# Gated linear attention with two expert layers on one core: 48-row transfers, the first expert weights on two queues, and the low parts of w_out by tile

## The chip, the cores and the metric

The kernel runs on one core of a Trainium2 chip. The time is the device time of one execution in microseconds (us). TensorE is PE in the profile, VectorE DVE, ScalarE ACT, GpSimd POOL, SyncE SP; PEld are TensorE's weight loads and SPq is the queue from which SyncE issues its DMAs.

## What is computed

Three stages run one after another on float32 data.

```
attention, B=4, H=8, S=768, D=40, for each t:
    m_new = max(f[t] + m, i[t]);  f_stab = exp(f[t] + m - m_new);  i_stab = exp(i[t] - m_new)
    C = f_stab * C + i_stab * outer(v[t], k[t]);   n = f_stab * n + i_stab * k[t]
    y[t] = sigmoid(o[t]) * (C @ q[t]) / max(|n . q[t]|, 1)
x = y as 3072 tokens x 320
experts, 8 of them with 4 slots each, F1=1024:
    logits = x @ phi;  slot_input = softmax(logits over tokens).T @ x
    slot_out[e] = relu(slot_input[e] @ w1[e]) @ w2[e];   x = softmax(logits over slots) @ slot_out
feed-forward, F2=2048:
    out = relu(x @ w_in)**2 @ w_out
```

## The kernel before

**Attention.** The 768 positions of each of the 4 batches are cut into NC = 6 chunks of L = 128, which makes 24 steps (b, c). Keys and queries of four heads stand one above the other in partitions 0 to 39 and 64 to 103 (`DP * r`, r = 0 or 1) of `qk_in`. A step has: `decay`, two matmuls over 10 rows of `row_x` and `row_y` that give the logarithms of the decay (L768); ACT's exponential (L587) and POOL's mask (L532); `score`, 16 matmuls of keys with queries (L779); DVE's product of both (L1134); `attend`, 16 matmuls with the carried state and the faded queries (L793) and 16 with the values (L800); `add_state` (L815); and turning, routing logits and gating of the step before. POOL fades the queries (`scale_q`, L525) with `fade_b`, which holds a row of fades broadcast over 40 partitions. In batches 1 to 3 the routing of the batch before (`rb`) is mixed in: in its step c=2 DVE works out combine weights and then copies `disp_cols` (L1223), and PE's `add_state` of the next step waits for that copy, since both use one PSUM bank (`side_use`, L894).

**Loads.** SP issues every DMA, in an order written out by hand, and waits on semaphores until a buffer is free. At step n it issues, for step n+3: two `row_x` pieces (L375), two fade rows (L384), two halves of `qk_in` (L359), `kv_in` (L366), and `o_in` for n+2 (L352). From step 1 to 16 it adds one 512 KB part of the first expert weights `w1_a` (L394) and after every second one 256 KB of `w1_b` (L398); at step 17 it loads all of `w2` of expert 0 (1280 KB, L401). Every load of qk has 2 transfers of 40 rows of 4 KB, every load of fades 2 transfers of 40 rows of four 512 B pieces.

**Start.** DVE scans the gates (`m_run`, `log_f`, `cum`), POOL works out `log_i` (L540), DVE `src` (L1301), and high and low parts of `cum` and `src` are made by ACT and DVE. SP copies them to `row_x` and `row_y` in 8 small transfers (`direct_cum`, `direct_src`, L414 and L419); PE's first `decay` waits for all of them. Then SP stores fades, cum and src in HBM (L433 to L435), loads qk, kv and o of later steps and phi (L440, L441), waits for all three stores and loads fades of steps (0,1) to (0,3). PE fills its waits with `stay_awake`, one 128x256 matmul per count that the profile shows as two records: 11 of them ahead of the first `decay`, 3 after the second. `add_state(0, 0)` waits for phi (L916).

**After attention.** PE computes the slots, the first expert matmuls (L992, L997), the second (L1012), and the product of the slots' outputs with w_in. The feed-forward runs in 6 blocks of 512 tokens with 16 tiles f each: a hidden tile (L1078), ACT's relu and square (L724, L729), DVE's split of the square in a high and a low part (L1387, L1389), and `out_tile` with 12 matmuls (L1090 to L1092) over `wo_hi` and `wo_lo`. w_out is loaded in 4 parts of 4 tiles; in the first block DVE splits parts 0 and 1 (L1371, L1373), ACT makes the high parts of 2 and 3 (L712) and POOL their low parts (L564), each in one instruction of 1280 columns.

## Time and profile before

| | us |
|---|---|
| median of 3 runs (lowest, highest) | 428.08 (426.44, 430.01) |
| the profiled execution, its own time | 429.25 |
| span of the profiled execution | 427.5 |
| PE busy | 389.8 (91%) |
| DVE, ACT, POOL busy | 242.3, 215.8, 84.3 |
| mean granted TensorE clock | 0.944 |

The span runs from the first to the last instruction on the engines; the profiled execution's own time has 1.75 us more around it. A share of busy time is a mean over stages with different limits.

### The profile page before, as it was taken

The numbers are of one execution on the slowest core, as the hardware profiler recorded it, in microseconds if no ns is written. First come the engines' busy times: TensorE is split into PE (matmuls) and PEld (weight loads), VectorE is DVE, ScalarE is ACT, GpSimd is POOL, SyncE is SP. The second block draws the span as 40 slices with busy tenths as digits, with TensorE's granted clock in tenths as the row PEclk, the third lists the DMA queues.
The fourth block names the chain that finished last, engine by engine and source line by source line (L and its number), as shares of the span: only waits on it lengthen the run. The fifth ranks groups of instructions, "written<-read, shape, count | busy, mean of one in ns | idle before, by whom it ended". The sixth has DMA issues, their size and how long they took to land.

```text
span 427.5 us, 9483 instructions
## 1 busy us (share of the span) xinstructions
PE 389.8 (91%) x3488; PEld 326.4 (76%) x3488; DVE 242.3 (57%) x544; ACT 215.8 (50%) x423; POOL 84.3 (20%) x102
## 2 busy tenths in 40 slices
PE   3899988679979869989994999999999999999996
PEld 2587766457766657743554999999999999999996
DVE  7649546352686377543049456556656556556553
ACT  3346534434445544511136366566666666666653
POOL 4456322433434437100006000000000000000000
PEclk9879968895889999999999799999999999999999
DMA  5368989989879975798940000100100100100001
GB/s 172 93 181 272 251 218 196 238 210 249 220 241 240 256 214 175 243 364 259 326 138 2 1 0 2 64 0 8 55 0 15 46 0 24 38 0 32 30 2 61
DMA packets 34387, 54.86 MB, mean 128 GB/s; under 512 B 2992, under 2 KB 26224, under 8 KB 34032
## 3 DMA queue, kind: packets, MB, share of 16 engines
q1 hardware_dynamic: 34352, 54.38, 44.4%
q8 instruction: 23, 0.38, 0.4%
q14 instruction: 12, 0.10, 0.1%
HBM read 49.86 MB, written 4.42 MB: 127 GB/s over the span
## 4 chain that ended last, share of the span: by engine, by line
PE 71%; DVE 8%; DMA 8%; SPq 8%; issue 2%; ACT 1%; POOL 1%; DVEq 0%
PE heads_banks L1090 7%; PE heads_banks L1091 7%; PE heads_banks L1092 7%; PE high_banks L1090 7%; PE high_banks L1092 7%; PE high_banks L1091 7%; DMA row_x<-cum_scratch 5%; PE low_banks L1078 5%; PE heads_banks L800 4%; PE low_banks L779 4%; DMA qk_in<-in_qk 3%; PE low_banks L1012 2%; PE heads_banks L936 2%; SPq L352 2%; PE heads_banks L793 2%
## 5 line engine op out<-in xcount | busy, mean ns | idle before, releaser
L724 ACT ACTIVATE relu_h<-low_banks 128x512 f32<-128x512 f32 x96 | 57.5, 599 | 71.2 <-PE low_banks L1078 70.6
L1387 DVE CAST sq_hi<-sq_h 128x512 fp32r<-128x512 f32 x96 | 43.7, 455 | 72.6 <-ACT sq_h L729 72.1
L1389 DVE TENSOR_TENSOR sq_lo<-sq_h,sq_hi 128x512 fp32r<-128x512 f32 x96 | 66.5, 692 | 3.3
L1090 PE MATMUL heads_banks<-wo_hi,sq_hi 128*128 128x320 f32 x192 | 60.0, 312 | 5.5 <-DVE sq_lo L1389 5.5
L729 ACT ACTIVATE sq_h<-relu_h 128x512 f32<-128x512 f32 x96 | 60.6, 632 | 3.0
L1091 PE MATMUL heads_banks<-wo_lo,sq_hi 128*128 128x320 f32 x192 | 59.9, 312 | 0.0
L1090 PE MATMUL high_banks<-wo_hi,sq_hi 128*128 128x320 f32 x192 | 59.9, 312 | 0.0
L1092 PE MATMUL heads_banks<-wo_hi,sq_lo 128*128 128x320 f32 x192 | 59.9, 312 | 0.0
L1091 PE MATMUL high_banks<-wo_lo,sq_hi 128*128 128x320 f32 x192 | 59.7, 311 | 0.0
L1092 PE MATMUL high_banks<-wo_hi,sq_lo 128*128 128x320 f32 x192 | 59.7, 311 | 0.0
L1134 DVE TENSOR_TENSOR att_w<-low_banks,att_w 128x512 f32<-128x512 f32 x48 | 30.9, 686 | 43.0 <-POOL att_w L532 23.6
L587 ACT ACTIVATE att_w<-low_banks 128x512 f32<-128x512 f32 x48 | 26.1, 595 | 36.3 <-PE low_banks L768 36.3
L1090 PEld LDWEIGHTS heads_banks<-wo_hi,sq_hi 128*128 128x128 f32 x192 | 36.6, 191 | 6.8 <-DVE sq_lo L1389 5.8
L779 PE MATMUL low_banks<-qk_in 40*128 40x128 f32 x384 | 31.9, 311 | 10.1 <-DMA qk_in<-in_qk 10.1
L1091 PEld LDWEIGHTS heads_banks<-wo_lo,sq_hi 128*128 128x128 f32 x192 | 36.6, 191 | 3.9
L779 PEld LDWEIGHTS low_banks<-qk_in 40*128 40x128 f32 x384 | 26.9, 210 | 15.2 <-DMA qk_in<-in_qk 10.8
L1078 PE MATMUL low_banks<-combT,sw_parts 128*128 (+1 forms) x96 | 38.0, 399 | 0.0
L1092 PEld LDWEIGHTS heads_banks<-wo_hi,sq_lo 128*128 128x128 f32 x192 | 36.6, 191 | 0.0
L1090 PEld LDWEIGHTS high_banks<-wo_hi,sq_hi 128*128 128x128 f32 x192 | 36.5, 190 | 0.0
L1091 PEld LDWEIGHTS high_banks<-wo_lo,sq_hi 128*128 128x128 f32 x192 | 36.5, 190 | 0.0
L1092 PEld LDWEIGHTS high_banks<-wo_hi,sq_lo 128*128 128x128 f32 x192 | 36.4, 189 | 0.0
L532 POOL TENSOR_SCALAR_AFFINE_SELECT att_w<-att_w 128x512 f32<-128x512 f32 x48 | 30.5, 659 | 10.5 <-ACT att_w L587 10.5
(170 smaller groups left out, 560.5 us busy)
## 6 DMA issues: line engine op xcount, KB each, us to landing
w_sb<-in_w SPq DMA_DIRECT2D x8, 1280.0 KB, 13.0
w_a<-in_w SPq DMA_DIRECT2D x16, 512.0 KB, 9.0
qk_in<-in_qk SPq DMA_DIRECT2D x48, 160.0 KB
kv_in<-in_kv SPq DMA_DIRECT2D x24, 320.0 KB, 10.9
o_in<-in_o_gate SPq DMA_DIRECT2D x24, 160.0 KB, 10.9
fade_b<-fade_scratch SPq DMA_DIRECT2D x40, 80.0 KB
out<-out_sb SPq DMA_DIRECT2D x5, 640.0 KB, 3.2
wo_raw<-in_w_out SPq DMA_DIRECT2D x4, 640.0 KB, 13.9
```

Of the source, the lines that this page charges most:

```text
L532: pool.affine_select(out=tile, in_=tile, compare_op=ALU.is_ge, fill=0.0, base=0, pattern=[[0, HP], [1, L]], channel_multiplier=-1).then_in ...
L587: act.activation(att_w[:, c % 2, HP * r:HP * (r + 1)], decay_bank[r][:, :].rearrange("p (h t) -> p h t", h=HP), ACT.Exp)\
L724: act.activation(relu_h[:, slot], bank[slot][:, :], ACT.Relu).then_inc(relu_done, 1)
L729: act.activation(sq_h[:, slot], relu_h[:, slot], ACT.Square).then_inc(sq_done, 1)
L779: mm = pe.matmul(score_bank[r][:, L * j:L * (j + 1)], qk_in[rows, s, 1, j], qk_in[rows, s, 0, j], start=True, stop=True)
L1078: pe.matmul(bank[slot][:, :], sw_parts[:, P * f:P * (f + 1)], combT[:, bass.ds(TB * tb, TB)], start=True, stop=True).then_inc(h_done, 1)
L1090: pe.matmul(o, sq_hi[:, slot, cols], wo_hi[:, f], start=f == 0, stop=False)
L1091: pe.matmul(o, sq_hi[:, slot, cols], wo_lo[:, f], start=False, stop=False)
L1092: mm = pe.matmul(o, sq_lo[:, slot, cols], wo_hi[:, f], start=False, stop=f == NF - 1)
L1134: ins = dve.tensor_tensor(tile, score_bank[r][:, :].rearrange("p (h t) -> p h t", h=HP), tile, ALU.mult)
L1387: dve.tensor_copy(sq_hi[:, slot], sq_h[:, slot]).then_inc(hi_done, 1)
L1389: dve.tensor_tensor(sq_lo[:, slot], sq_h[:, slot], sq_hi[:, slot].bitcast(F32), ALU.subtract).then_inc(lo_done, 1)
```

## The change

Loads: `load_qk` moves 48 rows per transfer instead of 40. The first covers rows 0 to 47 into partitions 0 to 47, the second rows 32 to 79 into partitions 56 to 103, so that the rows at the seam are moved twice, to partitions that no matmul of the scores reads. A fade transfer broadcasts one 2 KB row over 48 partitions; the fades' copy in HBM is laid out by batch and chunk and stored batch by batch. All of `w1_b` and the `w1_a` of experts 6 and 7 are issued by ACT at the very beginning (four transfers of 1 MB); the other 12 parts of `w1_a` are issued by SP at two steps in three, and at steps 3, 6, 9 and 12 a quarter of expert 0's w2.

Start: `log_i` is DVE's; `direct_cum` uses one transfer for both halves; two of the four `direct_src` are issued by ACT; fades of batch 0 are stored earlier, and fades of (0,1) loaded ahead of the remaining stores; fewer `stay_awake`.

w_out: ACT raises tiles 4 to 15 one at a time in the first block, DVE makes their low parts one at a time, POOL none.

```diff
+WIDE = 48
+W1_EARLY = 6
-            f_plus_m = sb("f_plus_m", [NS, S], stack=own)
+            f_plus_m = src
-        fade_dram = nc.dram_tensor("fade_scratch", [NS, S], F32, kind="Internal").ap()
+        fade_dram = nc.dram_tensor("fade_scratch", [B, NC, H * L], F32, kind="Internal").ap()
-        W1_PARTS = [(e, k) for e in range(E) for k in range(2)]
+        W1_PARTS = [(e, k) for e in range(W1_EARLY) for k in range(2)]
...
+        def direct_src(eng, k, r):
+            eng.dma_start(row_y[QUAD * r + k:QUAD * r + H:2, 0].bitcast(F32), src_parts[HP * r:HP * (r + 1), k].bitcast(F32))\
+                .then_inc(rows_direct, 16)
...
-                for r in range(2):
-                    sp.dma_start(qk_in[DP * r:DP * r + D, s], qk[b, c, r]).then_inc(qk_loaded[s], 16)
+                rows = qk[b, c].rearrange("r d k h t -> (r d) k h t")
+                sp.dma_start(qk_in[0:WIDE, s], rows[0:WIDE]).then_inc(qk_loaded[s], 16)
+                sp.dma_start(qk_in[DP + D - WIDE:DP + D, s], rows[2 * D - WIDE:2 * D]).then_inc(qk_loaded[s], 16)
...
-                    rows = fade_dram[H * b + HP * r:H * b + HP * (r + 1), L * c:L * (c + 1)]
-                    sp.dma_start(fade_b[DP * r:DP * r + D, s], rows.unsqueeze(0).broadcast_to([D, HP, L]))\
+                    row = fade_dram[b, c:c + 1, HP * L * r:HP * L * (r + 1)]
+                    sp.dma_start(fade_b[DP * r:DP * r + WIDE, s].rearrange("p h t -> p (h t)"), row.broadcast_to([WIDE, HP * L]))\
...
+            def store_fades(b):
+                to = fade_dram[b].rearrange("c (h t) -> h c t", h=H)
+                sp.dma_start(to, fade[H * b:H * (b + 1), :].rearrange("h (c t) -> h c t", t=L)).then_inc(rows_stored, 16)
...
+            def load_w2_first(i):
+                part = w2[0, 2 * P * i:2 * P * (i + 1)].rearrange("(k p) n -> p k n", p=P)
+                sp.dma_start(w2_sb[:, 0, 2 * i:2 * (i + 1)], part).then_inc(w2_loaded[0], 16)
...
             def direct_cum(k):
+                to = row_x[H + k:QUAD + H + k + 1:QUAD].rearrange("r j s t -> r j (s t)")
+                sp.dma_start(to.bitcast(F32), cum_parts[0:H, k, 0:ROW_RING * L].bitcast(F32)).then_inc(rows_direct, 16)
...
             direct_cum(1)
+            sp.wait_ge(gate_act, A_FADE)
+            store_fades(0)
             sp.wait_ge(gate_act, A_SRC)
-            direct_src(0)
+            direct_src(sp, 0, 0)
             sp.wait_ge(gate_vec, G_SRCLO)
-            direct_src(1)
-            sp.wait_ge(gate_act, A_FADE)
-            sp.dma_start(fade_dram, fade[:, :]).then_inc(rows_stored, 16)
+            direct_src(sp, 1, 0)
+            sp.wait_ge(rows_stored, 16)
+            sp.wait_ge(cleared, 5)
+            load_fades(0, 1)
+            for b in range(1, B):
+                store_fades(b)
...
-            sp.wait_ge(rows_stored, 48)
-            sp.wait_ge(cleared, 5)
-            load_fades(0, 1)
+            sp.wait_ge(rows_stored, 16 * (B + 2))
             load_fades(0, 2)
             load_fades(0, 3)
             sp.wait_ge(keyw_turned, 1)
-            sp.wait_ge(rows_direct, 128)
+            sp.wait_ge(rows_direct, 96)
...
-                if 0 <= n - W1_FIRST_STEP < 2 * E:
-                    load_w1_main(*W1_PARTS[n - W1_FIRST_STEP])
-                    if (n - W1_FIRST_STEP) % 2 == 1:
-                        load_w1_rest((n - W1_FIRST_STEP) // 2)
-                if n == W1_FIRST_STEP + 2 * E:
-                    load_w2(0)
+                turn, third = n // 3, n % 3
+                if third > 0 and 2 * turn + third - 1 < len(W1_PARTS):
+                    load_w1_main(*W1_PARTS[2 * turn + third - 1])
+                if third == 0 and 0 < turn <= KF1 // 2:
+                    load_w2_first(turn - 1)
...
-            pool.wait_ge(gate_vec, G_LOGF)
-            pool.tensor_tensor(log_i[:, :], i_in[:, :], m_run[:, 1:1 + S], ALU.subtract).then_inc(log_i_ready, 1)
...
             act.preload_act_table(ACT.Exp)
+            for g in range(2):
+                rest = w1[4 * g:4 * (g + 1), 2 * P:DM].rearrange("e p n -> p e n")
+                act.dma_start(w1_b[DP * g:DP * g + DM_LAST], rest).then_inc(w1_loaded, 16)
+            for e in range(W1_EARLY, E):
+                act.dma_start(w1_a[:, e], w1[e, 0:2 * P].rearrange("(k p) n -> p k n", p=P)).then_inc(w1_loaded, 16)
...
+            act.activation(fade[:, :], cum[:, :], ACT.Exp).then_inc(gate_act, 1)
             act.wait_ge(gate_vec, G_SRC)
             act.activation(src_parts[:, 0], src[:, :], ACT.Copy).then_inc(gate_act, 1)
+            act.wait_ge(rows_fixed, 1)
+            act.wait_ge(gate_act, A_SRC)
+            direct_src(act, 0, 1)
             act.wait_ge(rows_fixed, 2)
             copy_v(0, 0)
-            act.activation(fade[:, :], cum[:, :], ACT.Exp).then_inc(gate_act, 1)
+            act.wait_ge(gate_vec, G_SRCLO)
+            direct_src(act, 1, 1)
...
-                    if isinstance(tb, int) and tb == 0 and f in (1, 3):
-                        raise_w_out((f + 3) // 2)
+                    if isinstance(tb, int) and tb == 0 and f + WO_PART < NF:
+                        raise_w_out(f + WO_PART)
...
                 if (b, c) == (0, 0):
-                    stay_awake(3)
+                    stay_awake(1)
...
-            stay_awake(11)
+            stay_awake(9)
...
-                    if first and f % WO_PART == 0:
-                        part = f // WO_PART
-                        pe.wait_ge(wo_ready[part // 2], part % 2 + 1)
+                    if first and (f == 0 or f >= WO_PART):
+                        pe.wait_ge(wo_ready, max(f - WO_PART + 2, 1))
...
+            dve.tensor_tensor(log_i[:, :], i_in[:, :], m_run[:, 1:1 + S], ALU.subtract).then_inc(log_i_ready, 1)
...
+            def lower_w_out(f):
+                dve.wait_ge(wo_hi_ready[1], f - WO_PART + 1)
+                dve.tensor_tensor(wo_lo[:, f], wo_raw[:, f], wo_hi[:, f].bitcast(F32), ALU.subtract).then_inc(wo_ready, 1)
...
-                    if isinstance(tb, int) and tb == 0 and f == 1:
-                        split_w_out(1)
+                    if isinstance(tb, int) and tb == 0 and f + WO_PART < NF:
+                        lower_w_out(f + WO_PART)
```

## Rows read from the trace of the kernel before

**Rows 1.** Windows: engines' busy us (instructions), granted clock, DMA share, GB/s

```profile
0.00:24.00 24.00, 14.60 (x60) 10.71 (x62) 14.98 (x31) 9.34 (x12) 11.71 (x18) 0.90 0.51 142
80.00:100.00 20.00, 17.69 (x212) 12.68 (x214) 7.30 (x24) 9.02 (x22) 7.40 (x10) 0.85 0.91 232
179.00:190.00 11.00, 10.04 (x73) 6.49 (x71) 4.97 (x22) 3.21 (x11) 0.00 (x0) 1.00 1.07 368
```

**Rows 2.** The page's count of DMA packets by size

```profile
DMA packets 34387, 54.86 MB, mean 128 GB/s; under 512 B 2992, under 2 KB 26224, under 8 KB 34032
```

**Rows 3.** Waits of PE between 24 and 179 us: total, times, longest

```profile
PE low_banks L768 <- DMA row_x<-cum_scratch: 8.9, 7, 2.8
PE high_banks L815 <- DVE disp_cols L1223: 2.3, 1, 2.3
```

**Rows 4.** Timeline of PE in attention: start, us, line, idle before and releaser

```profile
54.16 1.09 PE L800 MATMUL heads_banks<-att_w,v_one 128*64 128x128 f32 x16
...
112.97 1.09 PE L800 MATMUL heads_banks<-att_w,v_one 128*64 128x128 f32 x16
...
125.99 1.97 PE L800 MATMUL heads_banks<-att_w,v_one 128*64 128x128 f32 x16
...
134.08 1.09 PE L800 MATMUL heads_banks<-att_w,v_one 128*64 128x128 f32 x16
...
144.31 1.09 PE L800 MATMUL heads_banks<-att_w,v_one 128*64 128x128 f32 x16
145.99 1.16 PE L779 MATMUL low_banks<-qk_in 40*128 40x128 f32 x16 [0.58 <-DMA qk_in<-in_qk]
...
150.55 0.56 PE L768 MATMUL low_banks<-row_x,row_y 10*128 10x512 f32 x2 [0.45 <-DMA row_x<-cum_scratch]
...
151.64 1.09 PE L800 MATMUL heads_banks<-att_w,v_one 128*64 128x128 f32 x16
...
173.14 1.09 PE L800 MATMUL heads_banks<-att_w,v_one 128*64 128x128 f32 x16
...
177.25 1.09 PE L800 MATMUL heads_banks<-att_w,v_one 128*64 128x128 f32 x16
```

**Rows 5.** Timeline of the start, POOL, SP's queue and PE

```profile
7.58 3.04 POOL L540 TENSOR_TENSOR log_i<-i_in,m_run 32x768 f32<-32x768 f32 x1 [4.79 <-DVE log_f L1295]
...
17.82 0.50 PE L768 MATMUL low_banks<-row_x,row_y 10*128 10x512 f32 x2 [2.06 <-DMA row_y<-src_parts]
...
20.54 0.56 SPq L441 DMA_DIRECT2D phi_sb<-in_phi  x1
...
23.83 1.98 PE L800 MATMUL heads_banks<-att_w,v_one 128*64 128x128 f32 x16
...
25.59 0.72 PE L815 MATMUL high_banks<-v_one,k_w 128*64 128x41 f32 x16
```

**Rows 6.** Costliest groups of the feed-forward: count | busy us, mean ns | idle before

```profile
L724 ACT ACTIVATE relu_h<-low_banks 128x512 f32<-128x512 f32 x96 | 57.5, 599 | 71.2 <-PE low_banks L1078 70.6
L1387 DVE CAST sq_hi<-sq_h 128x512 fp32r<-128x512 f32 x96 | 43.7, 455 | 72.6 <-ACT sq_h L729 72.1
L1389 DVE TENSOR_TENSOR sq_lo<-sq_h,sq_hi 128x512 fp32r<-128x512 f32 x96 | 66.5, 692 | 3.3
```

**Rows 7.** Timeline of the feed-forward's first block, DVE and PE

```profile
215.21 1.49 DVE L1373 TENSOR_TENSOR wo_lo<-wo_raw,wo_hi 128x1280 fp32r<-128x1280 f32 x1
...
227.19 4.14 DVE L1373 TENSOR_TENSOR wo_lo<-wo_raw,wo_hi 128x1280 fp32r<-128x1280 f32 x1
...
229.24 0.40 PE L1078 MATMUL low_banks<-combT,sw_parts 128*128 128x512 f32 x1
235.13 0.63 PE L1090 MATMUL heads_banks<-wo_hi,sq_hi 128*128 128x320 f32 x1 [5.50 <-DVE sq_lo L1389]
...
241.56 0.40 PE L1078 MATMUL low_banks<-combT,sw_parts 128*128 128x512 f32 x1
243.54 0.40 PE L1078 MATMUL low_banks<-combT,sw_parts 128*128 128x512 f32 x1
```

More of the change, by code:

```diff
@@ L140, in build_program @@
             qk_in = sb("qk_in", [P, 3, 2, HP, L], stack=own)
-            row_x = sb("row_x", [QUAD + H + 2, HP, ROW_RING, L], F32R, stack=own)
-            row_y = sb("row_y", [QUAD + H + 2, 2, S], F32R, stack=own)
+            row_x = sb("row_x", [2 * QUAD, HP, ROW_RING, L], F32R, stack=own)
+            row_y = sb("row_y", [2 * QUAD, 2, S], F32R, stack=own)
             k_w = sb("k_w", [P, 2, H, DP], stack=own)
@@ L296, in build_program @@
         wo_hi_ready = [sem(f"wo_hi_ready{i}") for i in range(2)]
-        wo_ready = [sem(f"wo_ready{i}") for i in range(2)]
+        wo_ready = sem("wo_ready")
         h_done = sem("h_done")
@@ L309, in build_program @@
         G_START, G_M, G_FM, G_LOGF, G_CUM, G_SRC, G_CUMLO, G_SRCLO, G_KEYW = range(1, 10)
-        A_CUM, A_SRC, A_FADE, A_KEYW = range(1, 5)
+        A_CUM, A_FADE, A_SRC, A_KEYW = range(1, 5)
         decay_bank, score_bank = bank[0:2], bank[2:4]
@@ L411, in direct_cum @@
             def direct_cum(k):
-                for r in range(2):
-                    p0 = QUAD * r + H + k
-                    sp.dma_start(row_x[p0:p0 + 1].rearrange("o j s t -> o j (s t)").bitcast(F32),
-                                 cum_parts[HP * r:HP * (r + 1), k, 0:ROW_RING * L].bitcast(F32)).then_inc(rows_direct, 16)
-            def direct_src(k):
-                for r in range(2):
-                    sp.dma_start(row_y[QUAD * r + k:QUAD * r + H:2, 0].bitcast(F32), src_parts[HP * r:HP * (r + 1), k].bitcast(F32))\
-                        .then_inc(rows_direct, 16)
+                to = row_x[H + k:QUAD + H + k + 1:QUAD].rearrange("r j s t -> r j (s t)")
+                sp.dma_start(to.bitcast(F32), cum_parts[0:H, k, 0:ROW_RING * L].bitcast(F32)).then_inc(rows_direct, 16)
             sp.wait_ge(rows_one_hot, 1)
@@ L559, in _ @@
                 mask(b, c)
-            for i in range(NF // WO_PART // 2, NF // WO_PART):
-                fs = slice(i * WO_PART, (i + 1) * WO_PART)
-                pool.wait_ge(wo_hi_ready[1], i - NF // WO_PART // 2 + 1)
-                pool.tensor_tensor(wo_lo[:, fs], wo_raw[:, fs], wo_hi[:, fs].bitcast(F32), ALU.subtract)\
-                    .then_inc(wo_ready[1], 1)
         @block.scalar
```

32 lines of the change are left out of this document (12 added, 20 removed).

## The prediction

> **What bounds the kernel now.** I read the windows first [rows 1]; behind the stretch and its length they give the busy time of PE, PEld, DVE, ACT and POOL, then granted clock, DMA share and GB/s. In the attention stage (80 to 100 us stands for it) PE is busy 17.7 of 20 us, the DMA engines have a share of 0.91 and move only 232 GB/s, and the clock is 0.85, a mix of the two levels 2.4 and 1.2 GHz. Between 179 and 190 us, where only 128-row transfers of w2 run, they move 368 GB/s. So in attention they are occupied without carrying what they can. The waits [rows 3] say how that reaches PE: between 24 and 179 us `decay` waits 8.9 us for `row_x`, 7 times. These are tiny transfers, late because they stand behind the big ones. The timeline [rows 4] shows the price of a wait beyond its length: after the 2.3 us that PE waited for `disp_cols`, the 16 matmuls of L800 at 125.99 take 1.97 us instead of 1.09. The clock is halved behind such gaps and a DMA gap costs twice.
>
> The packet count tells why the share is high [rows 2]. 2992 packets are under 512 B. phi's 128 B rows are 320 of them. The remaining 2672 come out exactly if each transfer leaves one small packet on every engine it uses and uses as many of the 16 as divide its rows: qk (48 transfers of 40 rows) and fades (40 of 40) on 10 engines each, 880 packets; every transfer of 128, 64 or 32 rows on 16; those of 8, 4 and 2 rows on as many. With 16 engines for qk and fades the count would be 528 higher. So I take it that 10 engines carry all of these two streams. The Trainium skill (DMA: Bandwidth & Descriptors, "Why a DMA increments its semaphore by 16 and not by 1") states this as a rule: the largest count up to 16 that divides the slowest dimension of both sides, each used engine adding to the semaphore at its end. By that rule the trace agrees, 2992 to the packet, and 48 rows would use 16.
>
> After attention PE is busy nearly throughout, but for one gap in the first feed-forward block: 5.50 us up to 235.13 [rows 7]. The rest of the feed-forward is PE's own time.
>
> **Part 1, 48 rows and the spread of weights.** KB per step on each of the ten engines before: qk 320/10 = 32, fades 160/10 x 5/6 = 13, kv 20, o 10, w1_a 32, w1_b 8, together 115; on the other six 70. The twelve steps from 54.16 to 144.31 took 7.51 us each [rows 4], so the ten moved 15.3 KB/us. In the stretch of 368 GB/s an engine moves 23.0. After: qk 384/16 = 24, fades 192/16 x 5/6 = 10, kv 20, o 10, and per step two thirds of a w1_a part and a third of a w2 quarter, (64 + 20)/3 = 28; together 92 on all 16. That takes 4.0 us at 23.0 and 6.0 us at 15.3. The fades also go from 320 pieces of 512 B a step to 96 of 2 KB. PE's own step without DMA waits is some 6.3 us with routing (below) and 5.1 us in batch 0 (23.83 to 54.16, six steps [rows 4, 5]). With routing the loads are under PE's time at either rate; in batch 0 only at the better one.
>
> What PE's time is when the waits go, by differences of L800's starts [rows 4]. First step of a batch: 151.64 - 144.31 = 7.33, less the waits of 0.58 and 0.45, 6.30. The other five steps are taken from batch 2, which shows no DMA wait there: 144.31 - 112.97 = 31.34. A batch: 37.64. Last batch, to its last L800: 6.30 + (134.08 - 112.97) + (177.25 - 173.14) = 31.52. From 54.16 that makes 2 x 37.64 + 31.52 = 106.8 instead of 123.1, a gain of 16.3 us. It includes in each batch the wait that is late next: PE's `add_state` for DVE's `disp_cols`, which batch 2 shows at 2.3 us; the DMA gaps gave DVE time for it in batches 1 and 3. Without it a batch loses 2.3 plus what the half clock cost behind it, about 0.9 twice (as L800's 1.97 against 1.09) and more in smaller pieces; 3.8 in all, 11.4 for three batches. The gain lies between 16.3 and 27.7 if the DMA waits vanish, and at 0 if they stay. I take 18, near the end that a row shows. The w2 of expert 0 in quarters removes one 1280 KB transfer in front of batch 3's row pieces; that is in these numbers. The remaining w2 loads are released by the end of attention as before and shift with it. Batch 0 I leave unchanged.
>
> **Part 2, the start.** POOL's `log_i` of 3.04 us [rows 5] becomes DVE's, in its own order; `src` starts a few tenths earlier. Two instead of four issues for cum and two of `direct_src` on ACT save SP four issues of 0.56 (L441's): row_y could land about 1.3 us sooner, near 16.5. Against that, ACT's two pieces stand in its queue behind 4.2 MB of w1. With SP's 1.9 MB of first loads, 6.1 MB take 16.6 us at 368 GB/s, so from about 2.5 us they land near 19, a little over 1 us later than the 17.82 of before. From there L800 of (0,0) followed after 6.0 us; two `stay_awake` less take off about 1.9: 4.1, so it starts at 20.6 to 23.1. Then PE waits for phi in front of L815. SP's issue of phi (20.54 before, landed by 25.59 at the latest) has the same work ahead: four issues saved, three fade stores and two fade loads moved ahead of it, plus the wait for the first store. So I put its issue a few tenths earlier at best, and L815 near 24.8 instead of 25.59: 0.8 gained, whatever the row pieces do between 16.5 and 20. Without the cover of phi, every us of row_y after 20 costs a us. ACT's four issues (2.2 us at 0.56) lie ahead of its copy to `row_x`, which is wanted only once cum is ready, after 7.58. Were each to block until its MB has moved (11.4 us), cum's high part would be some 5 us late; bounds of this part: 2 gained to 10 lost, and I take 0.8, the row of phi being the one that binds. The Trainium skill (DMA: Bandwidth & Descriptors, "Queues, rings and completion order") says that each issuer has one ring per DMA engine, consumed in order, and that the engines take turns between rings; by it ACT's pieces do wait behind w1 and SP's do not. No row of before has a DMA of ACT.
>
> **Part 3, w_out.** Before, DVE's second low part ran beside POOL's and took 4.14 us instead of 1.49, the sq_hi behind it waited, and PE stood still [rows 7]. The hidden tile after 229.24 and the one after it came at 238.49 and 241.56; at the period of 1.98 (243.54 - 241.56) the second was due at 229.24 + 3.96 = 233.20. That is 8.4 us lost, 5.5 as a gap and 2.9 at half clock. After: DVE has per tile 0.455 + 0.692 [rows 6] + a quarter of 1.49, 0.37: 1.52. ACT has two of 0.60 (the square costed like the relu) + at most 0.43: 1.63. Both are under PE's 1.98, so PE hides all 12 tiles; uncovered each would cost 0.4, 4.8 in all. POOL has nothing left there, so that the slow form of the low part goes. Bounds 4 to 8.4 gained; I take 8.4.
>
> **Sum.** 18 + 0.8 + 8.4 = 27.2. The span goes from 427.5 to 400.3, the profiled execution's own time from 429.25 to 402.1. The median of before is 1.2 lower than that execution; from it, 428.1 - 27.2 = 401.
>
> **Rivals.**
> *Clean attention*: the `disp_cols` wait stays small, since DVE's part is short when POOL isn't beside it. For it: batch 3 hides it entirely; against it: batch 2. 27.7 instead of 18: 392.
> *Half of the DMA waits stay*: batch 0 starts with the backlog of 4.2 MB and needs the better rate, and small `row_x` pieces still stand behind large ones on the same queue. For it: 6.0 us a step at 15.3 KB/us against 5.1. Gain of attention 9 instead of 18: 410.
> *No relief*: the DMAs are bound by bytes on the memory's side, not by ten engines, so that 48 rows only add 20% to two streams. For it: 232 GB/s at a share of 0.91; against it: 368 later, and the packet count. Gains of start and w_out alone: 419.
> *Slower*: transfers at the start get no more than the 142 GB/s of the first 24 us [rows 1], and ACT's row_y lies behind 6.1 MB: 43 us, landing at 45.5, L815 near 51, 25.5 lost. Such a rate would also leave attention bound by bytes, where 1472 instead of 1573 KB a step give 8; w_out gives 8.4. 428.1 + 25.5 - 8 - 8.4 = 437. With attention's gain gone it decides from a rate of some 230 GB/s down (row_y at 29), with it from 135. Against it: 142 is demand, since the share was only 0.51.
>
> **How the numbers follow.** Forecast 0.49, clean 0.15, half 0.23, no relief 0.09, slower 0.04. The forecast's own range is 397 to 405. From 391 to 414 the first three are held with what the start may lose; the last two are left out. Measurement of this kernel tells about 1% (4.3 us) from no change. All cases but the last are faster by more: 0.94; 0.02 for a mixture that lands within 1%; 0.04 slower.
>
> **What would show it.** Packets under 512 B: up, since 16 engines each take part in qk and fades. DMA share in attention lower at higher GB/s; waits of L768 for `row_x` below 2 us in all; L800's steps at 5 to 8 us; waits of L815 for `disp_cols` in two or three batches. L815 of (0,0) at 24.8, behind phi. In the feed-forward's first block no PE gap over 0.5 us and wo_lo on DVE at 0.4 us x12. It is wrong if L768 still waits over 6 us, if the first decay comes after 20, or if DVE's wait moves more than 4 us into any batch.

## The result and the profile after

The changed kernel takes 419.35 us (median of 10 runs, 416.18 to 422.82), the kernel before 428.17 on the same chips (10 runs, 424.19 to 432.83): a ratio of 0.9817 [0.9766, 0.9867]. It is faster, by 1.8% (the interval leaves out 1, and reaches across 2%) where 401 us would have been 6.3%, and 419.35 lies outside the range of 391 to 414.

Three stretches of the profiled execution say where the forecast failed. The first ends where the values' `attend` of step (1,0) starts, the second where the last one starts, the third is the rest of the span. The starts are rows of the timeline.

| us | to (1,0) | (1,0) to last | rest | span |
|---|---|---|---|---|
| before | 54.2 | 123.1 | 250.2 | 427.5 |
| forecast | 53.4 | 105.1 | 241.8 | 400.3 |
| after | 72.1 | 108.5 | 241.9 | 422.6 |

```profile
72.14 1.09 PE L807 MATMUL heads_banks<-att_w,v_one 128*64 128x128 f32 x16
...
180.66 1.09 PE L807 MATMUL heads_banks<-att_w,v_one 128*64 128x128 f32 x16
```

These two rows of the timeline of after answer to 54.16 and 177.25 of [rows 4]; `attend` is L807 here, `decay` L775, `score` L786, `add_state` L822. The start lost 18.7 us against the forecast, attention 3.4, the rest 0.1. This execution's own time is 424.35, 5.0 above the median, so the table holds more of the shortfall (22.3) than the medians do (18.4).

The windows of after, in the columns of [rows 1]:

```profile
0.00:24.00 24.00, 6.65 (x28) 5.57 (x29) 14.29 (x29) 6.92 (x7) 4.87 (x11) 1.00 0.94 237
24.00:40.00 16.00, 9.89 (x73) 7.29 (x72) 2.09 (x5) 3.57 (x8) 5.00 (x7) 0.81 0.77 201
40.00:60.00 20.00, 20.00 (x217) 15.64 (x217) 14.29 (x31) 8.46 (x20) 10.15 (x13) 0.64 0.62 187
60.00:80.00 20.00, 18.83 (x282) 14.37 (x282) 14.42 (x38) 11.37 (x28) 10.60 (x14) 1.00 1.06 243
80.00:100.00 20.00, 17.68 (x256) 12.97 (x255) 16.44 (x45) 10.23 (x27) 9.59 (x12) 1.00 1.06 254
222.00:239.00 17.00, 16.98 (x104) 14.87 (x101) 11.62 (x23) 12.59 (x24) 0.00 (x0) 1.00 0.01 5
```

PE is busy 6.65 us of the first 24 where it was busy 14.60; from 24 to 60 the clock is at its lower level of 1.2 GHz for much of the time, and a PE that is busy 20 of 20 us at a clock of 0.64 does little work. At 80 to 100 us the DMA share is higher than before, 1.06 against 0.91, with hardly more moved, 254 GB/s against 232. The forecast wanted a lower share at a higher rate. In the last row no gap is left.

The timeline of the start of after, ACT, SP's queue and PE; the line numbers of copies and issues are those of the changed kernel:

```profile
7.96 1.80 DVE L1297 TENSOR_TENSOR_SCAN m_run<-f_in,m_run,i_in 32x768 f32<-32x768 f32 x1 [4.13 <-DMA i_in<-in_i_gate]
...
10.19 1.91 ACT L647 ACTIVATE row_x<-att_w 40x2048 fp32r<-40x2048 f32 x1 [8.10 <-DMA att_w<-in_head_rows]
...
16.31 1.41 ACTq L333 DMA_DIRECT2D row_y<-src_parts  x1
16.91 0.43 SPq L395 DMA_DIRECT2D fade_scratch<-fade  x1
...
17.35 2.08 PE L786 MATMUL low_banks<-qk_in 40*128 40x128 f32 x16 [17.35 <-DMA qk_in<-in_qk]
17.39 1.32 SPq L333 DMA_DIRECT2D row_y<-src_parts  x2
...
19.82 0.47 ACT L592 ACTIVATE v_one<-kv_in 128x320 f32<-128x320 f32 x1 [3.60 <-DMA kv_in<-in_kv]
19.84 0.64 ACTq L333 DMA_DIRECT2D row_y<-src_parts  x1
...
27.66 0.79 SPq L390 DMA_DIRECT2D fade_b<-fade_scratch  x2
28.05 0.18 PEld L775 LDWEIGHTS low_banks<-row_x,row_y 10*128 10x128 f32 x2 [2.84 <-DMA row_y<-src_parts]
...
33.08 0.56 SPq L449 DMA_DIRECT2D phi_sb<-in_phi  x1
...
36.98 0.85 PE L822 MATMUL high_banks<-v_one,k_w 128*64 128x41 f32 x16 [3.67 <-issue]
```

Every small first load is late: the gates at 7.96, the heads at 10.19, qk at 17.35, kv at 19.82, and ACT's last `row_y` piece stands behind that kv. SP issued the store of the fades at 16.91 and then its `row_y` pieces, and got past its wait for the store only at 27.66, so 9 us went by before it could issue anything more. Phi, for which `add_state(0, 0)` waits, was therefore issued at 33.08 instead of 20.54; from its issue to its landing it took 3.8 us in both kernels. The first `decay` starts at 28.05 instead of 17.82 and `add_state(0, 0)` at 36.98 instead of 25.59 [rows 5].

PE's waits of after between 20 and 179 us, against [rows 3]:

```profile
PE high_banks L822 <- issue: 3.7, 1, 3.7
PE low_banks L775 <- DMA row_x<-cum_scratch: 3.5, 2, 2.0
PE high_banks L822 <- DVE disp_cols L1229: 3.5, 2, 2.0
PE low_banks L775 <- DMA row_y<-src_parts: 2.4, 1, 2.4
```

The wait for `row_x` fell from 8.9 us to 3.5, and that for `disp_cols` now comes in two batches. DMA time of the first 24 us by queue (packets, MB, share of 16 engines; q10 is ACT's), and the page's packet count:

```profile
q10 hardware_dynamic: 1010, 3.94, 66.9%
q1 hardware_dynamic: 777, 1.74, 26.7%
```

```profile
DMA packets 30904, 57.09 MB, mean 135 GB/s; under 512 B 3444, under 2 KB 20468, under 8 KB 30548
```

In the feed-forward's first block the low parts of w_out sit between DVE's splits of the square, one each:

```profile
230.54 0.43 DVE L1394 CAST sq_hi<-sq_h 128x512 fp32r<-128x512 f32 x1
231.00 0.69 DVE L1396 TENSOR_TENSOR sq_lo<-sq_h,sq_hi 128x512 fp32r<-128x512 f32 x1
231.61 0.48 DVE L1383 TENSOR_TENSOR wo_lo<-wo_raw,wo_hi 128x320 fp32r<-128x320 f32 x1
232.39 0.43 DVE L1394 CAST sq_hi<-sq_h 128x512 fp32r<-128x512 f32 x1 [0.29 <-ACT sq_h L736]
```

Where [rows 7] has 4.14 us for one low part and 5.50 us of an idle PE, DVE has 0.48 per tile and waits for ACT.

### The profile page after: what moved, and what is told of

Read it like the earlier page. It is cut to its first block, busy times and chain, and to the rows that moved or that the text cites. A ratio compares the mean times of both kernels' runs of the same rounds, so it can differ in the third digit from the quotient of the medians.

```text
span 422.6 us, 9491 instructions
## 1 busy us (share of the span) xinstructions
PE 380.3 (90%) x3480; PEld 319.3 (76%) x3480; DVE 247.3 (59%) x555; ACT 217.7 (52%) x433; POOL 75.5 (18%) x99
## 2 busy tenths in 40 slices
DMA packets 30904, 57.09 MB, mean 135 GB/s; under 512 B 3444, under 2 KB 20468, under 8 KB 30548
## 4 chain that ended last, share of the span: by engine, by line
PE 75%; DMA 9%; DVE 6%; issue 4%; POOL 2%; ACT 1%; SPq 1%; POOLq 0%; DVEq 0%; ACTq 0%
PE heads_banks L1097 7%; PE high_banks L1099 7%; PE high_banks L1097 7%; PE high_banks L1098 7%; PE heads_banks L1098 7%; PE heads_banks L1099 7%; PE low_banks L1085 5%; PE heads_banks L807 5%; PE low_banks L786 4%; DMA row_x<-cum_scratch 4%; DMA kv_in<-in_kv 4%; PE low_banks L1019 2%; PE heads_banks L800 2%; PE high_banks L822 2%; DMA row_y<-src_parts 2%
## 5 line engine op out<-in xcount | busy, mean ns | idle before, releaser
L1394 DVE CAST sq_hi<-sq_h 128x512 fp32r<-128x512 f32 x96 | 41.0, 427 | 66.9 <-ACT sq_h L736 66.4
L1097 PE MATMUL high_banks<-wo_hi,sq_hi 128*128 128x320 f32 x192 | 59.3, 309 | 0.0
L1098 PE MATMUL high_banks<-wo_lo,sq_hi 128*128 128x320 f32 x192 | 59.3, 309 | 0.0
L1099 PE MATMUL high_banks<-wo_hi,sq_lo 128*128 128x320 f32 x192 | 59.3, 309 | 0.0
L1099 PE MATMUL heads_banks<-wo_hi,sq_lo 128*128 128x320 f32 x192 | 59.0, 308 | 0.0
L786 PE MATMUL low_banks<-qk_in 40*128 40x128 f32 x384 | 31.8, 309 | 17.4 <-DMA qk_in<-in_qk 17.4
L786 PEld LDWEIGHTS low_banks<-qk_in 40*128 40x128 f32 x384 | 26.8, 210 | 22.5 <-DMA qk_in<-in_qk 17.3
## 6 DMA issues: line engine op xcount, KB each, us to landing
kv_in<-in_kv SPq DMA_DIRECT2D x24, 320.0 KB, 11.8
```

The costliest lines, as they stand in the source:

```text
L786: mm = pe.matmul(score_bank[r][:, L * j:L * (j + 1)], qk_in[rows, s, 1, j], qk_in[rows, s, 0, j], start=True, stop=True)
L1097: pe.matmul(o, sq_hi[:, slot, cols], wo_hi[:, f], start=f == 0, stop=False)
L1098: pe.matmul(o, sq_hi[:, slot, cols], wo_lo[:, f], start=False, stop=False)
L1099: mm = pe.matmul(o, sq_lo[:, slot, cols], wo_hi[:, f], start=False, stop=f == NF - 1)
L1394: dve.tensor_copy(sq_hi[:, slot], sq_h[:, slot]).then_inc(hi_done, 1)
```

## The experiments

Each comparison is with the kernel before on the same chip. The stretches of all of them, as in the table above:

| kernel | to (1,0) | (1,0) to last | rest | median | ratio |
|---|---|---|---|---|---|
| e1_wout_only | 51.9 | 126.0 | 241.9 | 421.49 | 0.9849 [0.9804, 0.9894] |
| e2_late_w1 | 75.0 | 100.6 | 242.0 | 419.95 | 0.9808 [0.9755, 0.9860] |
| e3_w1_on_sp | 60.4 | 120.5 | 241.9 | 427.17 | 0.9966 [0.9910, 1.0022] |
| e4_rows40 | 72.1 | 97.1 | 242.0 | 413.06 | 0.9662 [0.9607, 0.9716] |
| e6_spread_w1 | 59.5 | 113.2 | 242.0 | 416.11 | 0.9654 [0.9587, 0.9721] |
| e7_rows48_only | 54.3 | 130.8 | 250.0 | 436.81 | 1.0147 [1.0080, 1.0214] |
| e8_sp_rows40 | 56.1 | 126.1 | 242.0 | 424.42 | 0.9854 [0.9781, 0.9927] |
| e9_rows32_8 | 68.7 | 106.6 | 241.9 | 422.43 | 0.9846 [0.9782, 0.9911] |
| e10_qk128 | 67.6 | 96.7 | 242.0 | 410.02 | 0.9557 [0.9491, 0.9623] |
| e11_after_rowx | 70.6 | 100.6 | 241.9 | 410.52 | 0.9569 [0.9516, 0.9621] |
| e12_best | 59.3 | 108.8 | 241.9 | 411.96 | 0.9609 [0.9551, 0.9666] |
| e13_w1b128 | 55.8 | 108.7 | 241.9 | 411.86 | 0.9627 [0.9555, 0.9699] |
| e14_both128 | 48.4 | 99.4 | 242.0 | 391.47 | 0.9111 [0.9046, 0.9177] |
| e15_both128_phi_late | 60.1 | 96.9 | 241.9 | 397.36 | 0.9231 [0.9166, 0.9297] |

The stretches are from one execution each. Two kernels with the same loads between (1,0) and the end of attention, the changed kernel and e2, differ there by 7.9 us; smaller differences of that column carry nothing here without the ratio beside them. The profiled executions lie between 3.7 us under (e13) and 5.0 over (the changed kernel) the medians of their kernels.

**The parts alone.** e1 is the kernel before with the change's w_out edits and nothing else.

```diff
-                    if isinstance(tb, int) and tb == 0 and f == 1:
-                        split_w_out(1)
+                    if isinstance(tb, int) and tb == 0 and f + WO_PART < NF:
+                        lower_w_out(f + WO_PART)
```

> The kernel before with the w_out part of the change alone. If the gap in the first feed-forward block and the half clock behind it are what this part removes, PE has no gap over 0.5 us there, DVE's wo_lo takes 0.4 us a tile, and the time falls by 8.4 us, ratio 0.980. If DVE's or ACT's additional 0.4 us a tile sets the pace of the block instead, the tiles take over 2.0 us each and the gain is 4 us or less, ratio 0.990 or above.

The rest of its span is 241.9 us, as in all kernels with this edit, against 250.2 before and 250.0 in e7. So this part gives 8.1 to 8.3 us; the medians of e1's chip differ by 7.3.

e1's ratio, 0.9849, is not told apart from the changed kernel's 0.9817: their intervals overlap. All that the change does ahead of the feed-forward adds up to nothing that these times can tell, and the runs below say what it is made of.

e7 is the kernel before with its qk and fade transfers at 48 rows and nothing else.

```diff
-                for r in range(2):
-                    sp.dma_start(qk_in[DP * r:DP * r + D, s], qk[b, c, r]).then_inc(qk_loaded[s], 16)
+                rows = qk[b, c].rearrange("r d k h t -> (r d) k h t")
+                sp.dma_start(qk_in[0:48, s], rows[0:48]).then_inc(qk_loaded[s], 16)
+                sp.dma_start(qk_in[DP + D - 48:DP + D, s], rows[2 * D - 48:2 * D]).then_inc(qk_loaded[s], 16)
```

> The kernel before with 48-row qk and fade transfers alone (the fades still in pieces of 512 B). The forecast's theory, ten engines bind and 16 relieve them: the stretch from (1,0) to the last L800 shrinks from 123 to 110 or less, time 415 or less. Theory after e4_rows40, 48 rows cost: DMA share above 1.0 in attention at no higher GB/s than before, the stretch 125 to 137, time 430 to 441, ratio above 1.005.

It is slower than the kernel before, by 1.5%. Its wait of PE for `row_x` between 20 and 179 us; SP's DMA queue between 60 and 140 us, e7's and then the kernel before's (packets, MB, share of 16 engines); and e7's packets by the page:

```profile
PE low_banks L769 <- DMA row_x<-cum_scratch: 11.8, 7, 2.8
```

```profile
q1 hardware_dynamic: 10496, 18.67, 106.6%
```

```profile
q1 hardware_dynamic: 9782, 18.15, 87.1%
```

```profile
DMA packets 36579, 57.09 MB, mean 131 GB/s; under 512 B 3520, under 2 KB 28032, under 8 KB 36224
```

3520 is 2992 + 528 to the packet, which by the prediction's count is qk and fades on all 16 engines. It doesn't help: 3% more bytes take a share of 1.07 instead of 0.87, and the waits for `row_x` grow from 8.9 to 11.8 us. Having read the count of engines rightly, the prediction drew the wrong thing from it.

e4 is the changed kernel with 40 rows again.

```diff
-                sp.dma_start(qk_in[0:WIDE, s], rows[0:WIDE]).then_inc(qk_loaded[s], 16)
-                sp.dma_start(qk_in[DP + D - WIDE:DP + D, s], rows[2 * D - WIDE:2 * D]).then_inc(qk_loaded[s], 16)
+                for r in range(2):
+                    sp.dma_start(qk_in[DP * r:DP * r + D, s], qk[b, c, r]).then_inc(qk_loaded[s], 16)
```

> The changed kernel with qk and fades moved as 40 rows again (the fades' rows still in one piece of 2 KB). Theory, the 48 rows make attention's gain of 14.6 us: the packets under 512 B fall by 528, the stretch from (1,0) to the last L807 is back at 118 to 123 us, and the time is 10 to 15 us above the changed kernel's, 429 to 434. Rival, the lighter weights in attention and the longer pieces of the fades make it: the stretch stays at 107 to 111 and the time at 418 to 421.

Its ratio of 0.9662 against 0.9817 makes the 48 rows cost 1.5% here too, with intervals that don't touch. Its 413.06 us lie below both of the times expected. Its DMA queue between 60 and 140 us moves more than after's at a lower share:

```profile
q1 hardware_dynamic: 9700, 20.45, 86.8%
```

```profile
q1 hardware_dynamic: 9282, 19.25, 105.3%
```

The first is e4, the second after. With no row for `row_x` among e4's waits, its stretch of 97.1 us is near PE's own time; so the gain of 14.6 us that after has in attention came in spite of the 48 rows, and there was more to have.

**Where the first expert weights go.** e3 is the changed kernel with w1 and expert 0's w2 issued by SP as in the kernel before (48 rows stay); e8 is e3 with 40 rows.

```diff
-            for g in range(2):
-                ...
-                act.dma_start(w1_b[DP * g:DP * g + DM_LAST], rest).then_inc(w1_loaded, 16)
+                if 0 <= n - 1 < 2 * E:
+                    load_w1_main(*W1_PARTS[n - 1])
+                    if (n - 1) % 2 == 1:
+                        load_w1_rest((n - 1) // 2)
```

> The changed kernel with all w1 parts and the whole w2 of expert 0 issued by SP in the attention steps, as before. Theory, 16 engines for qk and fades relieve attention by themselves: the start is that of e2_late_w1, and the loads are 104 KB a step and engine instead of 115 on ten, so the stretch from (1,0) to the last L807 takes 108 to 116 us instead of 123; time 404 to 412. Rival, the gain of attention came from the 4.2 MB taken out of it and the 48 rows do nothing: that stretch takes 121 us or more and the time is 417 to 420.

> The changed kernel with w1 and w2 of expert 0 issued by SP as before (as e3_w1_on_sp) and 40-row qk and fades. It differs from e3_w1_on_sp by the rows alone. Theory, 48 rows cost about as much here as beside the early weights (the stretch was 108.5 against 97.1): the stretch is 108 to 113 instead of 120.5, time 415 to 419. Rival, with all of w1 in attention the rows don't matter: 120 and 426 to 429. If it comes below e1_wout_only (421.5) by more than its start explains, the 2 KB pieces of the fades give that.

e3's timeline of PE at the start:

```profile
16.08 0.50 PE L775 MATMUL low_banks<-row_x,row_y 10*128 10x512 f32 x2 [1.00 <-DMA row_y<-src_parts]
...
24.52 1.08 PE L822 MATMUL high_banks<-v_one,k_w 128*64 128x41 f32 x16 [4.07 <-issue]
```

Without the 4.2 MB in front the first `decay` starts at 16.08, and `add_state(0, 0)` at 24.52, where the prediction put it (24.8); the profile names no releaser for this wait, and that it is phi follows from e14 and e15 below. The 4.2 MB therefore cost the start 12.0 us by the first `decay` and 11.7 by (1,0) (72.1 against 60.4). In attention, where SP issues them in e3, they cost about as much by the profile (120.5 us against 108.5) and more by the times: e3's 0.9966 against 0.9817 makes the early issue, with w2 in quarters, worth 1.5%, and at 40 rows e8's 0.9854 against e4's 0.9662 makes it worth 1.9%, with intervals apart both times. This gain and the 1.5% that the 48 rows cost cancel, and w_out's part is what is left. The other start edits and the fades' longer pieces give nothing that the times show: e8, which has them, stands at 0.9854 beside e1's 0.9849. e8's ratio is 1.1% under e3's, with intervals that overlap by 0.0017, while its stretch is the longer one (126.1, where 108 to 113 was expected); the profile doesn't show 40 rows to be better here.

e3 shows one thing more. Its `add_state(0, 0)` comes 1.1 us earlier than before, and yet (1,0) comes 6.3 us later (60.4 against 54.2); in e8 and e13, with `add_state` at 24.30 and 24.10, it is at 56.1 and 55.8. The three kernels with the old start, the one before, e1 and e7, lie at 51.9 to 54.3. In front of `add_state` PE stands for 4.07, 3.83 and 3.66 us, and between 24 and 40 us the granted clock is 0.50, 0.70 and 0.71, where the kernel before has 0.94.

e2 lets ACT issue its 4.2 MB later, behind the last exponential of the gates; e6 (with 40 rows) issues them one each in steps (0,1), (0,3), (0,5) and (1,1).

```diff
             act.activation(keyw[:, :], keyw_log[:, :], ACT.Exp).then_inc(gate_act, 1)
+            for g in range(2):
+                ...
+                act.dma_start(w1_b[DP * g:DP * g + DM_LAST], rest).then_inc(w1_loaded, 16)
```

> The changed kernel with ACT's four transfers of w1 issued behind its keyw exponential instead of at the very beginning. Theory: these 4.2 MB hold up the first gate, head-row, qk and kv loads of SP, and that alone makes the start late (L822 of step (0,0) at 37 instead of 25 us). Then m_run starts near 3.8 us, the first decay comes at 16 to 18, L822 at 24 to 26, and the time is 12 to 17 us below the changed kernel's: 402 to 407, ratio to before 0.94 to 0.95. Rival: the new order of the start itself (wait for the fade store, row_y from ACT) costs it; then the first decay stays past 20 and the time above 414. Second rival: the 4.2 MB only move the congestion into batch 0, where `decay` or `score` then wait over 5 us; 408 to 414.

> The changed kernel with 40-row qk and fades (as e4_rows40) and ACT's four 1 MB transfers of w1 issued one each in steps (0,1), (0,3), (0,5) and (1,1) instead of at the very beginning. Theory, the 4.2 MB cost nothing once they run beside batch 0, where the DMA share was 0.6, and everything at the start: first decay at 16, L822 of (0,0) at 24 to 25, (1,0) reached at 57 to 62 instead of 72, the stretch from there to the last L807 97 to 103; time 400 to 406, ratio to before 0.935 to 0.95. Rival, they are congestion wherever they are: `decay` and `score` wait over 5 us in batch 0 and 1 and the time stays above 409.

```profile
38.70 1.08 PE L822 MATMUL high_banks<-v_one,k_w 128*64 128x41 f32 x16 [16.09 <-issue]
```

In this row of e2's timeline PE stands 16 us for phi: the first `decay` is on time, at 16.13, and the small transfer of phi, on SP's queue, is late beside ACT's bulk all the same. It took 17.6 us from its issue at 20.9 to its landing, where it took 3.8 before. e6 gets to (1,0) at 59.5 and pays in attention, 113.2 us against e4's 97.1; its time is e4's. e11 (40 rows, the 4.2 MB behind ACT's copy to `row_x`) and e12 (phi issued among the first loads, the two w1_a there, the two w1_b in steps (0,1) and (0,3)) are two more places:

> e4_rows40 with ACT's four early transfers issued behind its copy to row_x, so that gates, head rows and constants come in alone. Theory, the start is late because its first small loads and, later, the row pieces and fade store stand among the 4.2 MB: m_run starts near 3.8 instead of 8, but the row pieces and fade store at 12 to 14 us meet the same backlog, so that the first decay gains 2 to 6 us; time 407 to 412 against 413. Rival, only the total amount ahead of the row pieces matters: first decay at 27 again, time 412 to 415.

> 40 rows; phi issued ahead of the row pieces; ACT issues 2.1 MB (w1_a of experts 6 and 7) behind its copy to row_x and the two w1_b transfers in steps (0,1) and (0,3). Theory, phi's place held L822 of (0,0) for 4 us after a start without early loads, and 2.1 MB fit between 6 and 13 us: first decay 16 to 18, L822 of (0,0) at 20 to 22, (1,0) reached at 56 to 60, then 97 to 108 us; time 398 to 408. Rival, w1_b beside batch 0 congests it as in e6_spread_w1: 410 to 416.

```profile
31.76 0.79 PE L774 MATMUL low_banks<-row_x,row_y 10*128 10x512 f32 x2 [15.79 <-DMA row_y<-src_parts]
```

e11 moves the late transfer to `row_y`, as this row of its timeline shows. All places at which ACT issues the same 4.2 MB, at 40 rows, give 410.5 to 416.1 us. Of the times that the expectations of e2, e6, e11 and e12 put first, only e11's was met, and its first `decay` was still later than e4's, not earlier. Where the 4.2 MB stand decides which small transfer is late, and little else.

**Engines or partitions.** If neither the number of engines nor the bytes explain the rate, the destination is left: a transfer of 40, 48 or 64 rows lies in partitions 0 to 63 or in 64 to 127, never in both halves. e9 has e4's bytes, but each qk transfer is split in 32 rows (16 engines) and 8 rows.

```diff
                 for r in range(2):
-                    sp.dma_start(qk_in[DP * r:DP * r + D, s], qk[b, c, r]).then_inc(qk_loaded[s], 16)
+                    sp.dma_start(qk_in[DP * r:DP * r + 32, s], qk[b, c, r, 0:32]).then_inc(qk_loaded[s], 16)
+                    sp.dma_start(qk_in[DP * r + 32:DP * r + D, s], qk[b, c, r, 32:D]).then_inc(qk_loaded[s], 16)
```

> The changed kernel with fades of 40 rows and each half of qk moved as 32 rows and 8 rows: the 32 rows take 16 engines with 2 rows each, with no byte more than 40 rows have. If 48 rows cost because qk occupies all 16 engines, so that nothing is left for the other loads, the stretch is near the changed kernel's 108.5 and the time 417 to 421. If they cost because of their 20% more bytes or of how three rows an engine fall, it is near that of e4_rows40: 97 to 101, 411 to 415.

```profile
q1 hardware_dynamic: 9274, 18.69, 96.3%
```

e9 loses what e4 gained, 0.9846 against 0.9662, without the added bytes of the 48 rows. It has more transfers than e4, whose own cost isn't separated here; but e7 loses with the number of transfers unchanged. What e7 and e9 have in common is that a half's rows are spread over 16 engines, so the loss is put down to that.

e10 is the changed kernel with fades at 40 rows and all of a chunk's qk as one transfer of 128 rows. For that qk lies in HBM with 24 rows of zeros behind each 40, so it moves 512 KB where 40 rows move 320.

```diff
+                sp.dma_start(qk_in[:, s], qk[b, c]).then_inc(qk_loaded[s], 16)
```

> The changed kernel with fades of 40 rows and qk as one 128-row transfer, its rows laid out in HBM with zeros for the 24 rows of each half that no matmul of the scores reads: 512 KB a load, all 16 engines. Theory, 16 engines that write into the partitions of one half at once get in each other's way, and rows spread over all partitions don't: packets in attention are short again although a load has 60% more bytes than 40 rows; attention's GB/s rise to 280 or more, the stretch from (1,0) to the last L807 is 96 to 104, time 410 to 416. Rival, what counts is engines times pieces, wherever they go: the stretch is 110 or more, above the changed kernel's 108.5, and the time 419 or more.

```profile
q1 hardware_dynamic: 10316, 23.65, 86.7%
```

At e4's share of the DMA engines (86.8%) it moves 23.65 MB, zeros included, in place of 20.45, and 192 KB more per step cost nothing: 410.02 us. PE's stretch is no shorter than e4's, 96.7, since the loads no longer bind it there; the gain is at the start.

e13 makes a pair with e8. Its w1_b lies in HBM by pairs of experts, e and e + 4, so that four transfers of 128 rows take the place of eight of 64, one after every fourth part of w1_a. Bytes and engines (64 and 128 rows both use 16) are the same; the number of w1_b's transfers is halved.

```diff
-                sp.dma_start(w1_b[p0:p0 + DM_LAST, e % 4], w1[e, 2 * P:DM, :]).then_inc(w1_loaded, 16)
+                sp.dma_start(w1_b[:, q], w1r[q]).then_inc(w1_loaded, 16)
```

> e8_sp_rows40 with w1_b laid out in HBM so that it comes as four 128-row transfers of 512 KB instead of eight 64-row ones of 256 KB, the same bytes. Theory, 64-row transfers occupy 16 engines at half rate: w1_b costs half the engine time, some 4 to 5 us of all 16, and attention, bound by its loads there, takes 114 to 121 us instead of 126; time 414 to 420 against 424. Rival, the rows of a transfer don't matter: 124 or more and 422 to 427.

e8's DMA queue between 60 and 140 us, then e13's:

```profile
q1 hardware_dynamic: 7671, 18.43, 88.7%
```

```profile
q1 hardware_dynamic: 9194, 20.91, 87.2%
```

The ratio falls from 0.9854 to 0.9627, with intervals apart, for 2.1 MB that are only laid out otherwise. That is 2.3%, some 10 us. The stretch falls by 17 us, from 126.1 to 108.7, but 5 of them are the two profiled executions, one above its median and one below.

That the number of transfers isn't the cause is supported by the start of the changed kernel, where ACT issues four of 1 MB each. Its two of w1_b, with 64 rows, landed 8.7 and 14.0 us after their issue; its two of w1_a, with 128 rows, followed, the last 23.0 us after its issue. From 2 to 14 us the DMA engines moved 214 GB/s at a share of 1.01, and from 16 to 24 us 318 GB/s at 1.02.

**Both together.** e14 is e3 (SP issues w1) with e10's qk, e13's w1_b, fades at 40 rows, and phi issued among the first loads; e15 is the same with phi where the change has it.

```diff
             load_o(0, 0)
+            sp.dma_start(phi_sb[:, 0:2], phi[0:2 * P, :].rearrange("(k p) s -> p k s", p=P)).then_inc(phi_loaded, 16)
+            sp.dma_start(phi_sb[0:DM_LAST, 2], phi[2 * P:DM, :]).then_inc(phi_loaded, 16)
```

> No early loads on ACT; qk as 128 rows as in e10_qk128, w1_b as 128 rows as in e13_w1b128, fades of 40 rows, all of w1 and w2 of expert 0 issued by SP in the steps, phi issued ahead of the row pieces. Theory, attention's DMA bound was made of transfers into part of the partitions, and the start's loss of what stands ahead of its small loads: first L805 at 19 to 20, L820 of (0,0) right behind it at 20 to 22, (1,0) reached at 50 to 53, the stretch to the last L805 96 to 102, time 391 to 399, ratio 0.91 to 0.93. Rival, the 4.2 MB more in attention bring its waits back all the same: the stretch is 106 or more and the time 401 or more.

> As e14_both128, with phi issued where the change has it, behind qk, kv and o of step (0,2) and (0,1). Theory, phi alone holds L820 of (0,0) until 24 to 25 us and the idle before it keeps the clock at its lower level for some 20 us: (1,0) is reached 3 to 5 us later than in e14_both128, time 3 to 5 us more. Rival, the start is set by PE's own work there: within 1.5 us of e14_both128.

Windows of e14:

```profile
24.00:40.00 16.00, 15.40 (x248) 11.89 (x241) 14.24 (x35) 9.51 (x24) 10.56 (x12) 1.00 0.98 335
...
100.00:120.00 20.00, 18.21 (x265) 13.56 (x267) 13.27 (x40) 10.26 (x25) 9.89 (x12) 1.00 1.02 362
```

Its PE at the start, and e15's:

```profile
16.10 0.49 PE L772 MATMUL low_banks<-row_x,row_y 10*128 10x512 f32 x2
...
20.30 0.61 PE L819 MATMUL high_banks<-v_one,k_w 128*64 128x41 f32 x16
```

```profile
24.93 1.08 PE L819 MATMUL high_banks<-v_one,k_w 128*64 128x41 f32 x16 [4.48 <-issue]
...
31.79 1.97 PE L804 MATMUL heads_banks<-att_w,v_one 128*64 128x128 f32 x16
...
40.19 1.96 PE L804 MATMUL heads_banks<-att_w,v_one 128*64 128x128 f32 x16
```

391.47 us, 8.9% under the kernel before, with 335 and 362 GB/s moved in these windows, zeros included. Early phi is worth 5.9 us of the medians (397.36 against 391.47), more than the 3 to 5 expected: a 4.48 us gap, and behind it `attend` at 1.97 us instead of 1.09, the lower level of the clock, until past 40 us.

## Why the prediction missed

**Packets and engines.** Right. 2992 + 528 = 3520 is e7's count. The changed kernel has 3444, 76 fewer: its w1 comes in 16 transfers instead of 24 (128 packets fewer on 16 engines each), w2 of expert 0 in three more (48 more), and the start has a few more (e3, with the old w1 and w2 transfers, has 3524).

**Part 1, from engines to time.** Here is the first failed step: "together 92 on all 16. That takes 4.0 us at 23.0 and 6.0 us at 15.3". It took the engine as the unit of capacity and KB per engine as the load. e7 does exactly this spreading and is 1.5% slower; e4 undoes it and is 1.5% faster; e13 changes no engine count and gains 2.3% of the kernel. What the runs point to instead is whether a transfer reaches all 128 partitions or one half of them. From the rows of the queue between 60 and 140 us, MB over 80 us and over the share give an estimate of the rate at a share of 1 (shares come out above 1, so it serves to compare and is no limit): 219 GB/s in e7, 229 after, 243 in e9, 260 in e8, 294 in e4, 300 in e13 and 341 in e10. It rises where bytes go over to transfers of 128 rows (e8 to e13, e4 to e10), and where the transfers of one half use ten engines it is better than with sixteen (e4 against the changed kernel and e9, 260 before against e7). Why sixteen do worse than ten is not shown. The 368 GB/s of [rows 1], from which the 23.0 KB/us was taken, came from w2, all 128 rows; it was no rate for half a set of partitions.

The Trainium skill (SBUF — State Buffer, "Door 1: The DMA port swizzle (why `[64,N]` ≈ `[32,N]`)") says that DMAs enter SBUF by 16 ports, that partitions 0 to 63 reach the 8 of one parity and 64 to 127 the other 8, so that a transfer to 64 partitions is no faster than one to 32. By that rule 48 rows reach no more ports than 40 do, and the traces agree in that no rate was gained: 219 GB/s in e7, 260 before. They agree for w1_b as well, which took 2.3% off e8 when it was spread over both halves.

The size, 16.3 to 18 us of attention, came near (14.6 in the profile) for another reason. The prediction counted "per step two thirds of a w1_a part and a third of a w2 quarter" in place of the old w1 stream, and put it with the spread into one load per engine: of the 23 KB between 115 and 92, 12 are the lighter weights and 11 the spread, and neither was priced alone. e3 and e8 show that what gave the gain is the w1 that left the stretch (120.5 against 108.5 us, 126.1 against 97.1), of which the 64-row w1_b is the dear half (e13); the spread took some of it back (e4). One sum of this part doesn't come out either: 2.3 and twice 0.9 are 4.1 a batch and not 3.8, by which the upper bound would be 28.6. Of the waits, 3.5 us for `row_x` stayed where under 2 was forecast, and `disp_cols` came in two batches, as forecast. Clean attention, 95.4 us after (1,0), would have needed 40 or 128 rows: e4, e10 and e15 come to 97.

**Part 2, the start.** The second failed step, and the larger one: "0.8 gained, whatever the row pieces do between 16.5 and 20". It was 18.0 us lost by (1,0). Two terms of it failed first. The rate: 6.1 MB were set at 368 GB/s, to land near 19; the first 24 us moved 237 GB/s, by which 6.1 MB end at 26, and `row_y` was there at 28. Half of ACT's bulk was the 64-row w1_b, and the rate was 214 GB/s until it was nearly through and 318 behind it. And the order: only ACT's own `row_y` pieces were put behind the bulk. The trace puts everything small behind it, on both queues: gates 4.2 us later than before (`m_run` at 7.96, before at 3.75), heads, qk, then kv, on which ACT's `copy_v` waits ahead of its last `row_y` piece, and SP's store of fades, whose wait SP got past 10.8 us after the issue and which held all of SP's queue. The bounds of 2 gained to 10 lost were too narrow for that reason: they held ACT's chain alone. The prediction had set SP's pieces free of the bulk, since the engines take turns between the queues. But in the first 24 us SP's queue moved 1.74 MB where ACT's moved 3.94, and SP's later pieces stand behind SP's own 1.9 MB. That phi is next in line was right (24.52 in e3, 16.09 us of wait in e2, 5.9 us in e15 against e14), as was "without the cover of phi, every us of row_y after 20 costs a us", if the clock is added: the 11.4 us at `add_state(0, 0)` had become 18.0 at (1,0), at a clock of 0.81 and 0.64. The clock was a third term that this part left out, although Part 1 prices it for attention: it put `add_state` at 24.8 behind an idle PE and carried its 0.8 us on to (1,0). In e3, e8 and e13 `add_state` came where it was put, and (1,0) 1.6 to 6.3 us later than before.

**Part 3, w_out.** Right: 8.4 forecast, 8.3 in the stretch behind attention, and a wo_lo on DVE per tile. It takes 0.48 us and not 0.37 to 0.4, which PE hides as well (1.60 us of DVE per tile against 1.98).

**The rivals.** "No relief" had the number, 419, by luck, and the wrong cause: not bytes at the memory, since e10 moves 321 GB/s between 60 and 80 us and e14 362 between 100 and 120, beside the same work; and attention did gain 14.6 us, which the start lost again. The "slower" rival had the place that failed, ACT's `row_y` behind 6.1 MB, and a decisive rate of 230 GB/s that the chip (237) nearly met, but it asked for attention's gain to be gone as well, and was given 0.04. No case combined a bad start with a better attention, which is what came. "If the first decay comes after 20" stood there as a sign of being wrong, and it was the right one.

## What to carry to other kernels

Lay out what is loaded over all 128 partitions, even with zeros between the rows or in another order in HBM, before thinking of how many DMA engines a transfer uses; in e10, 192 KB of zeros per step cost nothing. Where PE has to stand for a few us, count the lower clock behind it as well as the gap. Before putting bulk loads at the very start, list every small transfer on any queue that something waits for in that time, and issue those that are cheap (phi here) first. A gain that a sum of parts gives to one edit should be tested for the edit alone: 48 rows looked like the cause of attention's gain and were a loss.

## What the runs showed of the hardware that was not expected

- The DMA share is no measure of how much is moved: between 60 and 140 us the queue's share was 86.7 to 88.7% in e8, e4, e13 and e10, and the MB were 18.43, 20.45, 20.91 and 23.65.
- Sixteen engines on 48 rows are slower than ten on 40: 18.67 MB took a share of 1.07 in e7, and 18.15 MB one of 0.87 in the kernel before.
- Small transfers on SP's queue are held up by bulk on ACT's. Phi took 17.6 us to land in e2 and had PE waiting for 16.09, and SP got past the store of fades 10.8 us after its issue in the changed kernel.
- Behind a gap of 4.48 us (e15 against e14) the clock was mostly at its lower level, 0.53 from 24 to 40 us against 1.00. By the profiled executions it cost 11.7 us by (1,0), of which later steps gave back 2.5; by the medians it cost 5.9 in all.
- Transfers of 1 MB to 64 partitions held the DMA engines at 214 GB/s from 2 to 14 us of the changed kernel; with those to 128 partitions it was 318 from 16 to 24, at the same share.
- A low part of 128x320 takes 0.485 us on DVE, more than a quarter of the 1.49 of 128x1280.
